# A fused attention and two-layer feed-forward kernel: softmax inside PSUM for the first batch, two hidden chunks ahead of the first outputs, another order of weight loads and splits in the first block

### What does this kernel compute?

```
x   = attention(q, mean8(k), mean8(v))      # 8 batches, 8 heads, 576 tokens, dim 64; keys pooled by 8: 72
x   = x as (4608, 512)
h   = x @ w_in                              # 512 -> 2048
g   = 0 if h <= -1, h if h >= 1, else (h + 1)^2 / 4
x   = g @ w_out                             # 2048 -> 512
h   = x @ w_in2 ; g = h * sigmoid(h)
out = g @ w_out2
```

### Which lines change?

It rewrites the start and leaves the arithmetic as it is. The parts:

1. **Softmax in PSUM.** For the first batch `take`, exp and the sum work in place in the PSUM banks of the scores (`early_s`: pair 0 in `ps_y`, pair 1 in `ps_h`, pairs 2 and 3 in `ps_y`), the sums too; only the last multiplication writes SBUF. Orders on PE, ACT and DVE change with it: DVE does `take` of pair 1 before it normalises pair 0.
2. **Pooling.** DVE pools the keys of pairs 0 and 1, and both halves of batch 1's keys, each with one strided reduction (`pool_at_once`); POOL pools pair 2's keys instead of DVE, and batch 1's keys no longer.
3. **`first_hidden` in parts**, so that hidden chunks whose bank is free start earlier; `hidden(0, 4)` and `hidden(0, 5)` come before `output(0, 0)`. Gates 2 and 3 of block 0 use `y_sb`.
4. **Weights.** Ten more landing places (`w_early`, laid over `wout_hi`), SP issues the first twenty pieces; ACT the rest at set chunks (`FIRST_BEGINS`). `ORDER` changes. High parts, and low parts on POOL (22 of 32) and DVE (10), follow tables by chunk.
5. **Slots.** In block 0 `first_slot` packs a unit's five slots into four places, so a unit of attention takes two chunks instead of two and a half. In all of blocks 0 to 7, Q is one slot earlier.

The core of the diff (left out: pure renames, semaphores, declarations, the DVE and ACT loops that follow the tables):

```diff
-PIECES = {2: [("K", 0)], 3: [("Q", 0)]}
+PIECES = {2: [("K", 0), ("Q", 0)]}
...
-        PIECES.setdefault(5 * _u + 3, []).append(("Q", _u))
+        PIECES.setdefault(5 * _u + 2, []).append(("Q", _u))
...
-FIRST_SLOTS = [[], [0], [1], [2], [3, 4], [5, 6, 7, 8]]
+def first_slot(k):
+    u, r = divmod(k, 4)
+    return [5 * u + (0, 1, None, 2)[r]] if r != 2 else []
...
-        if s < AHEAD + 2:
-            return [], FIRST_SLOTS[s]
-        return [2 * s - 3], [2 * s - 2]
+        return first_slot(2 * s - 5), first_slot(2 * s - 4)
...
+FIRST_LOW_POOL = {2: (11,), 3: (12,), 4: (13,), 5: (15,), 6: (17, 18), 7: (20,), 8: (22,), 9: (24,),
+                  10: (26,), 11: (28,), 12: (30,)}
+FIRST_LOW_DVE = {4: (10,), 5: (14, 16), 7: (19,), 8: (21,), 9: (23,), 10: (25,), 11: (27,), 12: (29,),
+                 13: (31,)}
+FIRST_BEGINS = {6: (20, 21, 22, 23), 7: (24, 25, 26), 9: (27, 28), 11: (29, 30), 12: (31,)}
...
-        ORDER = [0, 1, 2, 3, 8, 9, 10, 11, 4, 5, 6, 7] + list(range(12, W_PIECES))
+        ORDER = [0, 1, 2, 3, 8, 9, 10, 11, 4, 5, 6, 7, 12, 13, 16, 17, 18, 19, 14, 15, 20, 21,
+                 24, 25, 26, 27, 22, 23, 28, 29, 30, 31]
...
+        def pool_at_once(eng, raw, dst):
+            return eng.tensor_reduce(dst, raw[:].rearrange("p h (r d) -> p h d r", r=POOL), AXIS_X, ALU.add)
... SP
+            load_kv(k, 1, 0)
+            load_q_tail(0)
+            for n in range(6, 8):
+                load_weight(sp, n)
+            load_kv(k, 1, 1, second_k, second_k_landed)
...
+            for n in range(8, 15):
+                load_weight(sp, n)
+            sp.wait_ge(qT_made, 2)
             load_q(1, 0)
+            load_q(1, 1)
+            for n in range(15, 18):
+                load_weight(sp, n)
+            sp.wait_ge(kv_added, 3)
             load_kv(v, 1, 0)
+            for n in range(18, 20):
+                load_weight(sp, n)
... PE, first_block
+                first_place(0)
+                for s in range(AHEAD, AHEAD + 2):
+                    hidden(0, s, 0)
+                    first_place(s - AHEAD + 1)
+                for s in range(AHEAD):
+                    output(0, s, 0, 0)
+                    first_place(s + 3)
... PE, first batch
+            first_keys(2)
+            first_queries(2)
+            first_probs(0)
+            first_scores(2)
+            first_values(0)
+            first_probs(1)
+            first_keys(3)
+            first_queries(3)
+            first_values(1)
+            first_scores(3)
+            first_probs(2)
+            first_hidden(0, (2, 3))
+            first_values(2)
+            first_hidden(0, (1,))
+            first_probs(3)
+            first_hidden(1, (2, 3, 1))
+            first_values(3)
+            for c in range(2):
+                first_hidden(c, (0,))
+            for c in range(2, KC):
+                first_hidden(c, range(AHEAD))
... DVE
+            first_take(0)
+            first_take(1)
+            first_normalise(0)
+            first_normalise(1)
+            first_take(2)
+            first_input(0)
+            first_normalise(2)
+            first_input(1)
+            first_take(3)
+            first_normalise(3)
... POOL
-            split_low(2)
-            split_low(3)
-            for n in range(4, POOL_PIECES):
+            for n in range(2, 10):
                 split_low(n)
```

More of the change, by code:

```diff
@@ L91, in build @@
         win_lo = sb("win_lo", [P, KC, d_ff], F32R)
+        with ExitStack() as early:
+            early_q23 = early.enter_context(nc.sbuf_tensor("early_q23", [P, 2, d_model], F32))
+            second_k = early.enter_context(nc.sbuf_tensor("second_k", [keys, 4, POOL * dim], F32))
+            w_early = early.enter_context(nc.sbuf_tensor("w_early", [P, FC - LATE, d_model], F32))
         wout_hi = sb("wout_hi", [P, FC, d_model], F32R)
@@ L640, in one_block, with first_place @@
                 output(B, FC - 1, layer, fresh)
+            def first_place(k):
+                for slot in first_slot(k):
+                    attention_slot(0, slot, UNITS)
             def first_block():
[L643 to L652, removed]
+                first_place(0)
[5 more added lines that the diff above has]
+                    first_place(s + 3)
                 for s in range(AHEAD + 2, FC):
@@ L811, in copy_y, with split_and_load, first_gates, one_block @@
                                          ).then_inc(y_copied_act, 1)
-            def one_block(B, layer, units=0, loads=lambda s: (), more=True, first=False):
-                for s in range(FC):
+            def split_and_load(s):
+                for n in FIRST_HIGH.get(s, ()):
+                    split_high(n)
+                for n in FIRST_BEGINS.get(s, ()):
+                    load_weight(act, n)
+            def first_gates():
+                gate_begin(0, 0, 0)
+                gate_begin(0, 1, 0)
+                gate_high(0, 0)
+                gate_high(0, 1)
+                split_and_load(1)
+                gate_begin(0, 2, 0)
+                gate_begin(0, 3, 0)
+                gate_high(0, 2)
+                split_and_load(3)
+                attention_slot(0, 0, UNITS)
+                gate_begin(0, 4, 0)
+                attention_slot(0, 2, UNITS)
+                gate_high(0, 3)
+                split_and_load(4)
+                gate_begin(0, 5, 0)
+                gate_high(0, 4)
+                attention_slot(0, 5, UNITS)
+                split_and_load(5)
+                gate_high(0, 5)
+            def one_block(B, layer, units=0, loads=lambda s: (), more=True, start=0):
+                for s in range(start, FC):
                     before, behind = slots_of(B, s)
@@ L827, in one_block @@
                         split_high(n)
-                        if first and next_load(n) >= 0:
-                            load_weight(act, next_load(n))
                 copy_y(B)
@@ L960, in attention_slot @@
                     if kind == "S" and u < most:
-                        take(ps_a, unit(b, u), P if u > 0 else TAIL)
+                        rows = P if u > 0 else TAIL
+                        take(ps_a, unit(b, u), rows, probs_in(prob, rows))
                     if kind == "Q" and u < most and most > 1:
```

338 lines of the change are left out of this document (215 added, 123 removed).

### What did one profiled run look like?

One profiled execution on the slowest core, in us unless ns is written; L12 is line 12 of the kernel. 1 busy time (PEld: TensorE's weight loads), 2 busy tenths in 40 slices (PEclk: granted clock), 3 DMA queues, 4 the chain that ended last, 5 costly groups with the idle time before them and its releaser, 6 DMA issues.

```text
span 1724.0 us, 20982 instructions
## 1 busy us (share of the span) xinstructions
PE 1681.4 (98%) x7568; PEld 1358.6 (79%) x7568; DVE 692.6 (40%) x919; ACT 509.1 (30%) x856; POOL 535.8 (31%) x407
## 2 busy tenths in 40 slices
PE   6699999999999999999999999999999999999998
PEld 4567777787777778778887888888888888888887
DVE  5585747567464756642355321212121212121211
ACT  4333233232322323232344332322232223222221
POOL 5443433434253443522222222222222222222221
PEclk9899999999999999999999999999999999999999
DMA  7364443425243443420123110101010101000000
GB/s 181 89 170 122 99 108 96 118 76 114 88 112 102 96 118 76 126 63 27 43 86 116 49 50 0 49 0 49 0 49 0 48 0 42 7 34 15 24 0 24
DMA packets 139797, 114.96 MB, mean 67 GB/s; under 512 B 86676, under 2 KB 95892, under 8 KB 139764
## 3 DMA queue, kind: packets, MB, share of 16 engines
q1 hardware_dynamic: 136884, 109.28, 23.4%
q10 hardware_dynamic: 2880, 5.24, 1.0%
HBM read 74.65 MB, written 39.85 MB: 66 GB/s over the span
## 4 chain that ended last, share of the span: by engine, by line
PE 47%; issue 33%; POOL 13%; DVE 4%; ACT 2%; DMA 0%; POOLq 0%; SPq 0%; ACTq 0%; DVEq 0%
PE ps_y L588 8%; PE ps_y L589 8%; PE ps_y L590 8%; PE ps_h L588 8%; PE ps_h L590 8%; PE ps_h L589 8%; POOL g_lo L1070 6%; POOL kv_raw L277 5%; DVE g_tmp L993 1%; DVE wout_lo L904 1%; POOL v_sum L277 1%; DVE g_tmp L986 1%; DVE prob L932 0%; ACT g_tmp L794 0%; DVE row_den L927 0%
## 5 line engine op out<-in xcount | busy, mean ns | idle before, releaser
L1070 POOL TENSOR_TENSOR g_lo<-g_tmp,g_hi 128x512 fp32r<-128x512 f32 x288 | 373.6, 1297 | 1135.7 <-ACT g_hi L801 1135.7
L588 PE MATMUL ps_h<-x_hi,win_hi 128*128 128x512 f32 x1144 | 451.5, 395 | 1.9 <-DVE win_lo L904 1.8
L590 PE MATMUL ps_h<-x_hi,win_lo 128*128 128x512 f32 x1144 | 446.0, 390 | 0.0
L589 PE MATMUL ps_h<-x_lo,win_hi 128*128 128x512 f32 x1144 | 445.9, 390 | 0.0
L997 DVE TENSOR_TENSOR g_tmp<-g_tmp,ps_h 128x512 f32<-128x512 f32 x144 | 99.1, 688 | 579.5 <-ACT g_tmp L791 579.5
L588 PEld LDWEIGHTS ps_h<-x_hi,win_hi 128*128 128x128 f32 x1144 | 214.8, 188 | 60.6 <-issue 13.8
L801 ACT ACTIVATE g_hi<-g_tmp 128x512 fp32r<-128x512 f32 x288 | 182.4, 633 | 231.5 <-DVE g_tmp L993 125.8
L590 PEld LDWEIGHTS ps_h<-x_hi,win_lo 128*128 128x128 f32 x1144 | 215.0, 188 | 45.2
L589 PEld LDWEIGHTS ps_h<-x_lo,win_hi 128*128 128x128 f32 x1144 | 215.2, 188 | 43.2
L588 PE MATMUL ps_y<-g_hi,wout_hi 128*128 128x512 f32 x576 | 230.0, 399 | 13.4 <-DVE g_tmp L993 11.6
L589 PE MATMUL ps_y<-g_lo,wout_hi 128*128 128x512 f32 x576 | 226.3, 393 | 0.0
(11 more groups left out here) (105 smaller groups left out, 1238.3 us busy)
## 6 DMA issues: line engine op xcount, KB each, us to landing
p_dram<-x_raw SPq DMA_DIRECT2D x28, 384.0 KB, 2.3
kv_raw<-in_k_dram SPq DMA_DIRECT2D x16, 576.0 KB
y_dram<-y_sb SPq DMA_DIRECT2D x36, 256.0 KB, 2.1
x_raw<-y_dram SPq DMA_DIRECT2D x18, 512.0 KB, 4.4
out_dram<-y_sb SPq DMA_DIRECT2D x36, 256.0 KB, 2.1
kv_raw<-in_v_dram SPq DMA_DIRECT2D x15, 576.0 KB
x_raw<-x_dram SPq DMA_DIRECT2D x16, 512.0 KB, 4.2
q_pair<-in_q_dram SPq DMA_DIRECT2D x120, 64.0 KB, 5.0
```

Of the source, the lines that this page charges most:

```text
L588: mm(dst, w_h, a_h, start=first, stop=False)
L589: mm(dst, w_h, a_l, start=False, stop=False)
L590: return mm(dst, w_l, a_h, start=False, stop=last)
L1070: nc.gpsimd.tensor_tensor(g_lo[:, s % G_BUFS, :], g_tmp[:, s % T_BUFS, :], g_hi[:, s % G_BUFS, :].bitcast(F32), ALU.subtract).then_inc(g_l ...
```

### How long did it take before?

| | |
|---|---|
| median of 3 runs | 1724.82 us (1724.23 to 1727.0) |
| the profiled execution's own time | 1725.77 us |
| its span | 1724.0 us |
| PE busy | 1681.4 us, 98% of the span, 7568 instructions |
| DVE, ACT, POOL busy | 692.6, 509.1, 535.8 us |
| mean granted TensorE clock | 0.993 of full speed |

### Did it help?

Run time went down by 1.6%.

The changed kernel takes 1697.91 us (median of 4 runs, 1697.22 to 1700.66), against 1725.32 us (1724.23 to 1727.0) for the kernel before in the same session: a ratio of 0.9843, 95% interval 0.9826 to 0.986. The forecast was 1696 us, with a range of 1687 to 1711. The profiled execution took 1700.66 us with a span of 1698.9, 25.1 us less than the profiled 1725.77 of before.

A forecast was written before the change was run, and what follows sets the result against it. PE's own work bounds the kernel, with idle time to regain only in about the first 160 us. 1725.77 - 27.6 (start and block 0) - 2.2 (Q) = 1696.0; median 0.95 lower, plus 1: forecast 1696 us, range 1687 to 1711.

The forecast's parts named there:

- The bound: Whole kernel: PE's own work nearly everywhere; only about the first 160 us have idle PE time to win.
- First batch, 1.5 us: Start up to block 0's tail scores: they begin at 43.8 instead of 45.30, a gain of 1.5 us.
- The bound of twice (2.4): Strided key reduction at the start: upper bound 2.4 us if the 256-byte stride costs; 1.25 was taken.
- Reductions of keys over 1.5 us: Start, DVE's key pooling: a listed sign that the forecast is wrong, if a reduction exceeds 1.5 us.
- Scores 2 ending after 23: First batch on PE: a listed sign of being wrong; scores 2 were forecast to end at 22.2.
- Start and block 0, 27.6 us: Start through block 0: block 0 takes 87.9 us, block 1 starts at 131.7 instead of 159.3, gain 27.6.
- the rival that POOL, DVE or the loads bind in block 0: Block 0: late loads or low parts make PE wait, costing 8 us, 1704 to 1712; chance 0.21.
- the 11.6 us of waits go: Block 0: PE's two gate waits, 11.6 us, vanish as gates finish before hidden 4, hidden 5 and output(0, 0) need them.
- Q, 2.2 us: Blocks 1 to 6: Q one slot earlier removes qT waits, 1.0 in block 1, about 0.25 in each other; bounds 0 and 2.6.
- A block 1 that is longer than 100.8: Block 1: a listed sign that the forecast is wrong, if the block takes more than 100.8 us.
- I add 1 for waits that this reckoning misses: Whole kernel: an allowance of 1 us added to the median of 1695 for unforeseen waits, giving 1696.
- The sum: Whole kernel: profiled 1725.77 less 27.6 and 2.2 is 1696.0; median 0.95 lower, plus 1 for missed waits: forecast 1696.

The follow-up runs named there:

- the kernel with the stores first: Changed kernel, with SP storing block 0's output before loading the next values instead of behind that load: 1692.7 us, ratio 0.9813.
- the repeated kernel: The changed kernel run once more without edits, beside the kernel before: 1698.29 us, ratio 0.9839.

### Why was the prediction right, and where not?

- **The bound.** Right: PE's own work, with idle time to win only in the first 160 us. No PE wait for a gate is left in block 0, the clock there is 1.00.
- **First batch, 1.5 us.** Measured 1.0 in the profile. The sum is near, in part by luck, for the start is no fixed number: the same kernel has its start at 44.3 in two profiles, and its unchanged start code at 45.51 and 41.03 in two of the experiments. It depends on when PE's matmuls go from 1.2 to 2.4 GHz. The mis-sized term is the reduction: 1.87 us for 1024 columns and 3.85 for 2048, where I took 1.25 and 2.3 by elements. The bound of twice (2.4) held. "Reductions of keys over 1.5 us" was on the list of what would show me wrong, and it came. At the start it makes the first keys 0.6 later than I took (the additions gave PE its keys only 0.3 earlier); behind the two of batch 1 PE did not wait. "Scores 2 ending after 23" did not come (22.2).
- **Start and block 0, 27.6 us.** Measured 25.8: 1.0 in the start (1.5 forecast) and 24.8 in block 0 (26.1), which takes 89.2 us instead of the reckoned 87.9. The named waits in the difference are 1.0 for pT and 0.3 for ACT's copy; the rival that POOL, DVE or the loads bind in block 0 did not come. I had two prices for DVE's operations with two SBUF inputs there, 0.76 and 2.67; measured were 1.3 to 3.3 beside POOL, with no wait of PE for a low part. The step "the 11.6 us of waits go" came true, but its reason was partly wrong: hidden 5 before output 0 and the gates in `y_sb` are worth 1.8 to 2.5 us in block 0, alone or together, and it is DVE's gates with nothing between them that matter most. I had counted 2.8 us for two interleaved gates without seeing that this grouping was the edit that did it, so the largest term was right partly by luck.
- **Q, 2.2 us.** Too small, and outside its own bounds of 0 and 2.6: 3.9 alone. I took PE's idle time for qT (2.2 in six waits) as the whole price. Five passes get 0.5 shorter each, where the named wait averages 0.25; block 1, for which I had 1.0, gained 0.05. What the other half of a pass's gain is made of was not looked into.
- **"A block 1 that is longer than 100.8"** was on the list of what would show me wrong, and it came: 104.4. "I add 1 for waits that this reckoning misses" was the mis-sized term: the wait (2.6 and 2.0 us in two profiles) and the low clock behind it cost 5.6 and 3.8 us against the kernel with the stores first, and made block 1 longer than before by 3.6 and 1.8. I had listed what stands behind the new waits on SP's queue up to piece 19, not at the end of the block, where the wait for the third pooling of the keys and a load stood ahead of the stores.
- **The sum.** By the profiles, start and block 0 gave 25.8 (forecast 27.6), block 1 took 3.6 (forecast a gain of 1.0), five passes gave 2.65 and the rest 0.3 (forecast 1.2 together): 25.1 of 29.8. The miss against the median is 1.9 us instead of those 4.7, since this profiled execution is 2.75 slower than the median of its kernel; the repeated kernel's profile gives 27.6. That the forecast came so near is partly luck, since the errors of its terms partly cancel: 1.8 us (start and block 0) and 4.6 (block 1) less was gained than forecast, and 1.7 more in the rest.

### What carries over to other kernels?

When an engine waits for one of several like results, look at what its producer does between them before touching buffers or the consumer's order: work between the gates was worth 9.7 us of block 0, the consumer's order and the buffers 1.8 to 2.5. When a block gets shorter, read every queue at its end as well as at its start: a load that used to go out early may now stand ahead of a store which holds the last buffers. And an operation with two SBUF inputs on VectorE beside an unbroken run of GpSimd work has no single price (0.42 us alone became 10.44 once, others of 128x512 took 1.3 to 3.3), so on a path that waits for it a dearer reduction can be the cheap form.

### What did the runs show of the hardware?

- A VectorE addition of 72x256 with two SBUF inputs took 10.44 us beside eight GpSimd operations in a row, 0.42 without them; another, of 128x576, took 1.56 us inside three in a row.
- A reduction over eight values that lie 256 bytes apart takes 1.87 us for 72x1024 and 3.85 to 3.90 for 72x2048, some 1.8 to 1.9 ns a column; a reduction of 128x576 in order, over 72 values each, takes 0.76, 1.3 a column. Whether the stride or the short groups cost the difference was not tested.
- The moment at which TensorE goes from 1.2 to 2.4 GHz differs between executions of the same start: scores 1 took 1.25 us at 12.36 in the kernel with the stores first and 2.29 at 12.45 in the changed one, where PE idled and worked in the same way. It goes with a start that moved by up to 4.5 us (41.03 to 45.51). That it explains the spread of the changed kernel's runs is not shown: its two profiled executions have the same start and differ by 2.5 us.
- A store of 256 KB issued right behind a load of 576 KB landed after 5.9 and 6.5 us in the two profiles of the changed kernel, the median of all such stores is 2.1. With the load out 4.8 us earlier, or behind the stores, the slowest of these stores took 4.2 and 3.6 to 4.3.
- TensorE fell to 1.2 GHz behind a wait of 2.56 us in block 1 of the changed kernel: the granted clock from 140 to 146 us is 0.73, and the matmuls there take 0.63 us instead of 0.39.
